# Three expert products issued alternately with the halves of two second layers

### What is the reference?

```python
def reference(q, k, v, proj, w1, w2, domain_probs, w_in, w_out, g_ln):
    x = masked_attention(q, k, v, proj)          # becomes 1536 tokens x 512
    p = domain_probs / (domain_probs.sum(-1, keepdims=True) + 1e-9)
    y = 0
    for e in range(4):                           # 4 experts, w1[e] 512 x 1024, w2[e] 1024 x 512
        y += p[:, e:e+1] * (np.maximum(x @ w1[e], 0) @ w2[e])
    h = y @ w_in                                 # 512 x 1024
    s = h * softmax(h)
    n = (s - s.mean(-1)) / sqrt(s.var(-1) + 1e-6) * g_ln
    return n @ w_out                             # 1024 x 512
```

### What does the change do?

Three of the seven products of each pair (`s2`, `s3`, `s4`) are now issued one matmul at a time in alternation with six matmuls of a `down` half. The first half of the first `down` goes with `s2`, its second half follows alone; the first half of the second `down` goes with `s3`, its second half with `s4`. The waits for `g_lo_done`, `down_split` and (for the chunk's first block) `y_scaled` move ahead of the alternating stretches.

```diff
--- before.py
+++ after.py
@@ -1637,6 +1637,39 @@
                     mm = pe.matmul(bank[:, b, 0:HC], lo, xh, start=False, stop=(dd == 1), skip_group_check=True)
                 return mm
 
+            def down_half(n, f, half):
+
+                if half == 0:
+                    pe.wait_ge(g_lo_done, 4 + FB * n + f + 1)
+                for d in (2 * half, 2 * half + 1):
+                    if f == 0:
+                        pe.wait_ge(y_scaled, DB * n + d + 1)
+                    hi, lo = (w_of(w, f)[:, w_cols(f, DM + d * P, P)] for w in (w_hi, w_lo))
+                    pe.matmul(bank[:, Y0 + d, :], hi, g_hi[:, f % GR, :], start=(f == 0), stop=False)
+                    pe.matmul(bank[:, Y0 + d, :], hi, g_lo[:, f % GR, :], start=False, stop=False)
+                    mm = pe.matmul(bank[:, Y0 + d, :], lo, g_hi[:, f % GR, :], start=False, stop=(f == FB - 1))
+                return mm
+
+            def product_with_down(b, w_at, x_at, start, n, f, half):
+
+                if half == 0:
+                    pe.wait_ge(g_lo_done, 4 + FB * n + f + 1)
+                for dd in range(2):
+                    d = 2 * half + dd
+                    if f == 0:
+                        pe.wait_ge(y_scaled, DB * n + d + 1)
+                    hi, lo = (w[:, dd * P:(dd + 1) * P] for w in w_at)
+                    xh, xl = x_at[dd]
+                    dh, dl = (w_of(w, f)[:, w_cols(f, DM + d * P, P)] for w in (w_hi, w_lo))
+                    gh, gl = (g[:, f % GR, :] for g in (g_hi, g_lo))
+                    pe.matmul(bank[:, b, 0:HC], hi, xh, start=(start and dd == 0), stop=False, skip_group_check=True)
+                    pe.matmul(bank[:, Y0 + d, :], dh, gh, start=(f == 0), stop=False)
+                    pe.matmul(bank[:, b, 0:HC], hi, xl, start=False, stop=False, skip_group_check=True)
+                    pe.matmul(bank[:, Y0 + d, :], dh, gl, start=False, stop=False)
+                    mm = pe.matmul(bank[:, b, 0:HC], lo, xh, start=False, stop=(dd == 1), skip_group_check=True)
+                    last = pe.matmul(bank[:, Y0 + d, :], dl, gh, start=False, stop=(f == FB - 1))
+                return mm, last
+
             def pair(n, e, c, p):
 
                 q = pair_of(e, c, p)
@@ -1662,19 +1695,22 @@
                 product(3, s1, t1, True)
                 pe.wait_ge(u1_done, q + 1)
                 pe.wait_ge(w_step, w_forms_of(e, p) + 6)
-                product(u, s2, t2, False).then_inc(form_full, 1)
                 if p >= 1:
                     pe.wait_ge(down_split, FB * e + 2 * p - 1)
-                down(late[0], late[1])
+                sixth, ends = product_with_down(u, s2, t2, False, late[0], late[1], 0)
+                sixth.then_inc(form_full, 1)
+                down_half(late[0], late[1], 1).then_inc(g_used, 1)
                 pe.wait_ge(u2_done, q + 1)
                 pe.wait_ge(w_step, w_forms_of(e, p) + 9)
-                product(u, s3, t3, False).then_inc(form_full, 1)
                 if p >= 1:
                     pe.wait_ge(down_split, FB * e + 2 * p)
-                down(late[0], late[1] + 1)
+                seventh_sum, ends = product_with_down(u, s3, t3, False, late[0], late[1] + 1, 0)
+                seventh_sum.then_inc(form_full, 1)
                 pe.wait_ge(w5_done, q + 1)
                 pe.wait_ge(w_step, w_forms_of(e, p) + W_FORM)
-                product(3, s4, b22, False).then_inc(form_full, 1)
+                third, ends = product_with_down(3, s4, b22, False, late[0], late[1] + 1, 1)
+                third.then_inc(form_full, 1)
+                ends.then_inc(g_used, 1)
                 pe.wait_ge(c22_done, q + 1)
                 pe.wait_ge(up_split, FB * e + 2 * p + 2)
                 product(u, a22, t4, False).then_inc(form_full, 1)
```

### What did one profiled run look like?

How to read it: one execution, slowest core, us unless ns; L and a number is a source line. 1 busy time by engine, 2 the same in 40 slices (tenths; PEclk the granted TensorE clock), 3 DMA queues, 4 the chain that set the end, 5 groups by cost and what they waited for, 6 DMA issues and landing times. The chain is left out here.

```text
span 883.5 us, 14362 instructions
## 1 busy us (share of the span) xinstructions
PE 871.5 (99%) x5055; PEld 779.0 (88%) x5055; DVE 500.8 (57%) x991; ACT 327.9 (37%) x744; POOL 532.6 (60%) x653
## 2 busy tenths in 40 slices
PE   8999999999999999999999999999999999999998
PEld 7999999999888878899999999999999998878886
DVE  7988889889567761333243423243333333967763
ACT  6888888888311111111221221111122121333332
POOL 7478665573495617993049972079952289997600
PEclk9999999999999999999999999999999999999999
DMA  6787667753348792174043164141461333000001
GB/s 198 187 219 185 159 182 215 195 130 87 94 131 275 260 316 101 49 262 179 13 168 104 58 233 167 41 181 54 159 234 61 119 108 120 13 25 17 21 23 49
DMA packets 54814, 119.08 MB, mean 135 GB/s; under 512 B 7024, under 2 KB 28144, under 8 KB 52184
## 3 DMA queue, kind: packets, MB, share of 16 engines
q1 hardware_dynamic: 48360, 74.52, 29.0%
q10 hardware_dynamic: 6384, 43.65, 13.6%
HBM read 76.12 MB, written 18.51 MB: 107 GB/s over the span
## 5 line engine op out<-in xcount | busy, mean ns | idle before, releaser
L1095 ACT ACTIVATE g_hi<-c_even 128x512 fp32r<-128x512 f32 x36 | 22.8, 632 | 241.2 <-DVE c_even L1358 241.2
L1218 DVE TENSOR_SCALAR_CACHE_REDUCE masked<-bank 128x768 f32<-128x768 f32 x96 | 91.6, 956 | 13.8 <-PE bank L1533 7.5
L1225 DVE TENSOR_TENSOR pt_lo<-bank,pt_hi 128x384 fp32r<-128x384 f32 x192 | 97.5, 549 | 2.6 <-ACT pt_hi L983 2.6
L983 ACT ACTIVATE pt_hi<-bank 128x384 fp32r<-128x384 f32 x192 | 84.1, 491 | 27.5 <-PE bank L1544 27.5
L974 ACT ACTIVATE prob<-masked,row_min 128x768 f32<-128x768 f32 x96 | 90.1, 939 | 9.1 <-issue 5.4
L1352 DVE TENSOR_TENSOR c_odd<-bank,c_odd 128x256 f32<-128x256 f32 x36 | 15.3, 425 | 125.8 <-PE bank L1637 125.8
L1544 PE MATMUL bank<-ident,prob 128*128 128x128 f32 x576 | 79.1, 272 | 1.7 <-DVE pt_lo L1225 1.1
L761 POOL TENSOR_SCALAR wa_hi<-w_raw 128x512 fp32r<-128x512 f32 (+1 forms) x32 | 19.9, 623 | 94.5 <-PE bank L1637 80.5
L1616 PE MATMUL bank<-g_hi,wb_hi 128*128 128x512 f32 x192 | 75.3, 392 | 0.3 <-DVE g_lo L1293 0.3
L1616 PE MATMUL bank<-g_hi,wa_hi 128*128 128x512 f32 x192 | 75.2, 391 | 0.0
L1617 PE MATMUL bank<-g_lo,wb_hi 128*128 128x512 f32 x192 | 75.2, 391 | 0.0
(11 more groups left out here) (304 smaller groups left out, 2578.1 us busy)
## 6 DMA issues: line engine op xcount, KB each, us to landing
x_all<-x_rows ACTq DMA_DIRECT2D x9, 2560.0 KB, 9.1
w_raw<-weights_in SPq DMA_DIRECT2D x72, 256.0 KB, 2.8
q_hihi<-q_hi SPq DMA_DIRECT2D x30, 192.0 KB, 4.2
x_all<-x_rows ACTq DMA_DIRECT2D x5, 1024.0 KB, 11.7
x_rows<-x_all SPq DMA_DIRECT2D x18, 256.0 KB, 4.4
w_raw<-weights_in SPq DMA_DIRECT2D x8, 512.0 KB, 6.7
t_rows<-form_tail SPq DMA_DIRECT2D x4, 1024.0 KB, 6.1
form_tail<-x_rows ACTq DMA_DIRECT2D x4, 1024.0 KB, 11.3
```

The costliest lines, as they stand in the source:

```text
L983: act.activation(pt_hi[:, m % PT, :], turned(m), ACT.Copy).then_inc(pt_hi_done, 1)
L1218: dve.tensor_scalar(halves(masked[k % 3][:]), slot(r), CLAMP, None, ALU.min, ALU.min, accum_out=row_min[:, k % 3:k % 3 + 1]).then_inc(slot ...
L1225: dve.tensor_tensor(pt_lo[:, m % PT, :], turned(m), f32(pt_hi[:, m % PT, :]), ALU.subtract).then_inc(pt_lo_done, 1)
```

### How long did it take before?

| what | before |
|---|---|
| time, median of 3 runs | 886.5 us (885.48 to 887.27) |
| the profiled execution: its time, its span | 885.37 us, 883.5 us |
| TensorE matmuls busy | 871.5 us (99%), 5055 instructions |
| VectorE, ScalarE, GpSimd busy | 500.8, 327.9, 532.6 us |
| granted TensorE clock | 9 tenths or more in all 40 slices |
| TensorE idle before L1616 (first matmul of a `down` quarter), whole run | 0.3 us |
| ScalarE `g_hi<-c_even`, 128x512 | 632 ns mean |

### What was predicted before the run?

The prediction took TensorE alone, streaming without a gap, to set the time where the change acts. It summed 886.5 + 1.3 (alternation) + 1.5 (new waits) = 889.3, rounded to 889 us, 8 in 10 between 885.3 and 892.5.

### What happened to the run time?

The kernel now needs 1.1% more time.

| what | before | after |
|---|---|---|
| time, median | 886.56 us (885.48 to 887.27, 4 runs) | 895.09 us (894.54 to 897.46, 4 runs) |
| ratio to before | | 1.0107, 95% interval [1.0092, 1.0122] |
| span of the profiled execution | 883.5 us | 893.2 us |
| TensorE matmuls busy | 871.5 us | 877.2 us |
| the experts' stretch, from the first to the last matmul of 256 columns of experts 1 to 3 | 356.95 to 735.86: 378.9 us | 357.62 to 744.83: 387.2 us |

The change made the kernel 8.5 us slower by the medians (895.09 against 886.56, a factor of 1.0096); the ratio on record is 1.0107. In the two profiled executions 8.3 us lie between the first and the last narrow matmul (256 columns; the wide ones have 512) of experts 1 to 3. The remaining 1.4 us between the two spans (9.7 less 8.3) lie outside the changed stretch and are within what single executions scatter.

What follows compares the result with a forecast made beforehand.

Steps and rivals of the forecast that it cites:

- That alternation hides nothing: TensorE in the experts' pairs: it already streams without a gap, no matmul is removed, so alternating only changes shape-following cost or creates waits.
- The way to 880 us: Narrow matmuls behind wide ones: if 0.11 us holds every time and wide ones stay at 0.229, 6.5 us go; faster by over 0.2%: 0.19.
- The size of the alternation, 0 to 2.6 us, say 1.3: TensorE's alternated stretches: 0 to 4 ns for each of 648 alternations, 1.3 us taken.
- the two transitions: TensorE rows before the change: first wide matmul after a narrow one takes 0.24 us, first narrow after a wide one 0.11.
- The mechanism of the new wait: A chunk's first pair: scaling starts 0.72 us later, shifting `c_even`, `g_hi`, `g_lo`, while the next second layer starts earlier.
- The size of the wait, 0.1 to 0.2 us in nine chunks, 1 to 2 us: TensorE in chunks' first pairs: `g_lo` ends at 496.31, wanted at 496.2; 1.5 us taken in the sum.
- In other pairs the chain keeps over half a microsecond: Pairs other than a chunk's first: the chain to `g_lo` keeps over half a microsecond of room.
- The range, up to 892.5 us: Whole kernel: 8 in 10 that the time falls between 885.3 and 892.5 us.
- the two terms: Added to the time before: alternation, 0 to 2.6 us, and new waits of TensorE, 1 to 2 us.

### Why was the prediction wrong?

The main cause of the 8.5 us (886.6 to 895.1, about 1%): TensorE, which never waited in the experts' pairs before beyond the very first, now waits for `g_lo` (the remainder of the hidden activations, written by VectorE and read by the second layer), 5.6 us in eleven of 36 pairs. It wants `g_lo` six narrow matmuls (0.72 us) earlier, because the second layer starts beside `s2` instead of behind it; and in each chunk's first pair `g_lo` comes later, because the scaling of the finished second layer waits for the end of `s4`, and `c_even`, which leads to `g_lo`, queues behind that scaling on VectorE. In three of these pairs the later start also puts `g_lo` behind a GpSimd operation that holds it up, 1.05 us lost in each. The other 2.7 to 2.9 us are the price of alternating, some 4.4 ns for each of 648 narrow and wide neighbours.

- **That alternation hides nothing: right.** I argued that TensorE streams without a gap and that only the cost of one shape behind the other can change. The pair without a gap went from 10.52 to 10.60 us. With the waits kept and the matmuls grouped instead of alternated it was 10.54. The way to 880 us, 0.01 us saved at each narrow matmul behind a wide one, is out with it: three of each take 1.05 us, no less than in runs of their own kind.
- **The size of the alternation, 0 to 2.6 us, say 1.3: under-sized.** It is 2.9 us by the pairs (36 x 0.08 us), just above the top of what I allowed. I had the two transitions in single rows rounded to 0.01 us (0.24 and 0.11 us), which bound the term no better than 0 to 4 ns each.
- **The mechanism of the new wait: right.** I said that the scaling would start later, that `c_even`, `g_hi` and `g_lo` would shift with it, and that the next second layer would want `g_lo` earlier. Both halves are needed: with only `s2` alternated (early demand, supply as before) the kernel took 887.2 us against 885.6 for the kernel before on the same chip, and 0.6 us of gaps were left. With `s2` whole again and the other two alternated (late supply, demand as before) it took 889.4 us with 0.9 us of gaps. With `c_even` put ahead of the first scaling, which takes the shift off and a little more, the experts' stretch was 3.2 us shorter than in the changed kernel and the gaps fell from 5.6 to 2.5 us.
- **The size of the wait, 0.1 to 0.2 us in nine chunks, 1 to 2 us: the step that failed.** It is 5.2 us in nine chunks, 0.23 to 0.50 us in six of them and 1.05 us in three. I took `g_lo`'s own duration, 0.96 us, from one chunk, moved it along with the shift, and set its end against the start that TensorE wants, with nothing between the two. My numbers gave 0.13 us (an end at 496.31 against 493.3 + 2.88 = 496.18), 1.2 us for nine chunks. The traces show three terms to add and one to take off. `g_lo` took 0.85 to 1.66 us, 1.19 on average: 2.1 us more. The matmul started 0.26 us behind the end of `g_lo`, which I had put at nothing: 2.3 us. The matmul behind it started 0.07 us late as well: 0.7 us. And `g_lo` moved by 0.60 us, not by the 0.72 I said: 1.1 us less. Together that is 5.2 us.
- **What makes `g_lo` long:** it depends on what GpSimd does when it starts. In the three long cases `g_lo` was shifted from a start between the two operations of GpSimd's weight split, 0.28 us behind the start of the 0.63 us one (0.88 us), to one just behind the start of the 1.3 us one (1.66 us), and this alone is 0.8 us three times, 2.3 us. With `c_even` ahead of the scaling, `g_lo` was ahead of that operation again (1.11 us) and these three gaps were gone. No run moved GpSimd's work by itself; that it sets the length rests on the times of the 36 instances.
- **A stop costs more than the lateness: left out.** After each gap the second matmul also starts 0.07 to 0.08 us later than in a stream (457.14 to 457.34 us, 0.20 instead of 0.12). With the three long gaps shown as 0.81 us idle though 1.05 us are lost by the starts, and most short ones not shown, the idle figures add up to only 2.9 of 5.6 us.
- **"In other pairs the chain keeps over half a microsecond": wrong in two.** In the second and third pair of the last chunk `g_lo` took 1.79 and 1.78 us, having started 0.06 us behind GpSimd's 1.3 us operation, and TensorE lost 0.2 us each time.
- **The range, up to 892.5 us:** with the two terms at their upper ends as I had them the sum is 891.1. The range had no room for the 0.26 us between `g_lo` and the matmul, nor for `g_lo` itself growing longer, which the trace of the kernel before already shows (0.69 to 1.66 us over its 36 instances).

The Trainium skill has a rule for this, in "SBUF — State Buffer", section "Who interferes with whom": a VectorE instruction with two inputs in SBUF contends with a GpSimd instruction that reads SBUF, and the order of issue decides which one blocks. This case agrees: `g_lo` reads `c_even` and `g_hi`, and when it started behind GpSimd's operation it ended 0.54 to 0.55 us after that one's end (456.88 against 456.33 us, and 411.84 against 411.30 us in the kernel with `c_even` first). Where it started with no GpSimd operation running, at 476.65 us, it took 0.69 us, and the GpSimd operation that began beside it 0.95 instead of 0.40 us.

What stays open is why alternating costs 4 ns a time, and what passes in the 0.26 us between the end of `g_lo` and the matmul (0.15 us in the two later pairs). Grouping in sixes brought a pair back from 10.60 to 10.54 us, and 12 or 6 alternations instead of 18 cost 5 and about 3 ns each; the traces show the sum, not what in the engine makes it.

### What carries over to other kernels?

When TensorE streams without waits and the reordering removes no matmul, there is time to gain only if the starts come closer together, and here they moved apart. Before such a change is made, ask of each stretch how much earlier it wants its operands and how much later it signals its results, and set the two against the slack of the chain between them, here VectorE to ScalarE to VectorE in a chunk's first pair. Count the time from the end of the operation that is waited for to the start of the one that waits. Do not carry an operation's duration along when its start is shifted: look at its shortest and longest instance and at what runs beside it at the new time. And put the link that leads back to the bottleneck ahead of bulk work in an in-order queue, but check what the bulk work releases elsewhere: here it moved another engine's operation onto the link.

### What was not expected of the hardware?

- One VectorE operation (128x512, both inputs in SBUF) took from 0.69 to 1.79 us, by whether and how far a GpSimd operation had run when it started: it ended 0.54 to 0.55 us after that operation's end in 22 of 36 instances, and took 0.69 us with none running.
- Matmuls of 256 and of 512 columns alternated, each with its own weight load, cost about 4.4 ns more per pair of them than in runs of their own kind (0.08 us for 18). By single starts this hides in the rounding; only the period of a whole pair shows it.
- TensorE's matmul started 0.26 us behind the end of the VectorE operation it waited for in nine pairs, 0.15 us in two.
- After a wait of TensorE the next two starts lie 0.19 to 0.20 us apart instead of 0.12, so that each stop costs 0.07 to 0.08 us on top.
